# First rows and weights of the gated layer fetched during the expert stage

### What does this kernel compute?

```python
q_pool = q.reshape(4, 8, 576, 2, 64).mean(axis=3)
attn = softmax(q_pool @ k.T / 8)                    # k, v: (4, 8, 1152, 64)
x = (attn @ v).transpose(0, 2, 1, 3).reshape(2304, 512)

logits = x @ w_gate                                 # (512, 8)
e_idx = argmax(logits, axis=1)
gate_w = softmax(logits)[arange(N), e_idx]
eom = sigmoid(x @ w_output_gate)
for e in range(8):                                  # w1[e]: (512, 1024), w2[e]: (1024, 512)
    m = e_idx == e
    y[m] = gate_w[m, None] * eom[m, e, None] * (relu(x[m] @ w1[e]) @ w2[e])

g = y @ moe2_w_gate                                 # (512, 1536)
out = (g * sigmoid(g) * (y @ moe2_w_val)) @ moe2_w_out   # (1536, 512)
```

### Which lines change?

Three row tiles, three raw weight buffers and three output tiles of the gated layer now lie in one tensor, `kept`, which takes the place of half of `x_all` in the earlier stages. In the expert stage SyncE loads the first three weight pieces once the scatters are done. After its last weight split GpSimd reads the number of tiles in use into a register, waits until that many stores have landed, gathers the first three tiles of rows and scales them there; VectorE no longer scales them. The rows of `ys_dram` behind the first 2304 are set to zero during attention. In the gated stage the first waits, loads, gathers and scales are gone, and everything from the fourth piece and the fourth row tile on stays.

```diff
@@ -32,7 +32,8 @@
             return ctx.enter_context(nc.sbuf_tensor(name, shape, dt))
 
         self.ident = ident
-        self.x_all = sb("x_all", [P, NT * D])
+        self.x_half = [kept, sb("x_half1", [P, NT // 2 * D])]
+        self.x_tiles = [self.x_half[t // (NT // 2)][:, t % (NT // 2) * D:(t % (NT // 2) + 1) * D] for t in range(NT)]
         self.w16 = sb("w16", [P, DC * 2 * experts])
         self.w16_parts = sb("w16_parts", [P, DC * 4 * experts], F32R)
         self.stack16 = sb("stack16", [4 * experts, 2 * experts])
@@ -53,11 +54,12 @@
     def load_x(self, sp, i):
         t0, t1 = X_LOADS[i]
         D = self.x_dram.shape[1]
-        sp.dma_start(self.x_all[:, t0 * D:t1 * D].rearrange("p (t d) -> p t d", d=D),
+        half, tiles = self.x_half[t0 // (len(self.x_tiles) // 2)], len(self.x_tiles) // 2
+        sp.dma_start(half[:, t0 % tiles * D:(t0 % tiles + t1 - t0) * D].rearrange("p (t d) -> p t d", d=D),
                      self.x_dram.rearrange("(t p) d -> p t d", p=P)[:, t0:t1, :]).then_inc(self.x_loaded[i], 16)
 
 
-def attention(nc, q, k, v, w_gate, w_out_gate, w1, x_dram, xs_dram, shared):
+def attention(nc, q, k, v, w_gate, w_out_gate, w1, x_dram, xs_dram, ys_dram, shared):
 
 
 
...
@@ -319,6 +322,11 @@
                 sp.dma_start(xs_dram.rearrange("(t p) d -> p t d", p=P),
                              zeros[:, :].rearrange("p (o d) -> p o d", o=1).broadcast_to([P, n, 512])
                              ).then_inc(x_stored, 16)
+                tokens = x_dram.shape[0]
+                sp.dma_start(ys_dram[tokens:, :].rearrange("(t p) d -> p t d", p=P),
+                             zeros[:, :].rearrange("p (o d) -> p o d", o=1).broadcast_to([P, n - tokens // P, 512])
+                             ).then_inc(ys_zeroed, 16)
                 next_v(1)
                 next_kq(2)
                 next_kq(3)
@@ -347,6 +355,7 @@
                 for i in range(X_EARLY):
                     shared.load_x(sp, i)
 
+                sp.wait_ge(ys_zeroed, 16)
                 store(LAST - 1)
                 store(LAST)
 
...
@@ -901,6 +911,8 @@
         tile_ei = sb("tile_ei", [P, TILES], I32)
         up_i = sb("up_i", [P, E], I32)
         down_i = sb("down_i", [P, E], I32)
+        stores_f = sb("stores_f", [P, 2])
+        stores_i = sb("stores_i", [P, 1], I32)
 
         raw, raw_loaded = shared.raw_w, shared.raw_loaded
 
...
@@ -998,6 +1012,7 @@
                 xs = xs_dram.rearrange("(t p) d -> t p d", p=P)
                 ys = ys_dram.rearrange("(t p) d -> t p d", p=P)
                 sp.dma_start(xs_raw, xs[FIRST]).then_inc(xs_loaded, 16)
+                load_next(sp)
                 sp.wait_ge(y_ready, 1)
                 sp.dma_start(ys[0], y_sb).then_inc(y_stored, 16)
                 with sp.Fori(FIRST, TILES - 1) as i:
@@ -1040,11 +1055,26 @@
                             ).then_inc(gathered_x[i], 16)
                     nc.gpsimd.indirect_dma_start(
                         out=xs_dram, out_offset=bass.IndirectOffsetOnAxis(ap=slot_i[:, t:t + 1], axis=0),
-                        in_=x_all[:, t * D:(t + 1) * D], in_offset=None).then_inc(scattered, 16)
+                        in_=x_tiles[t], in_offset=None).then_inc(scattered, 16)
                 residues(1, 1, range(W1P, PIECES))
                 with pool.Fori(2, E, 2) as e:
                     residues(e, 0)
                     residues(e + 1, 1)
+                pool.wait_ge(tables_ready, 1)
+                used = pool.snap(pool.value_load(stores_i[0:1, 0:1], min_val=16 * E, max_val=16 * TILES))
+                pool.wait_ge(y_stored, used)
+                nc.gpsimd.tensor_tensor(stores_f[:, 1:2], ones_e[:, 0:1], ones_e[:, 0:1], ALU.add)
+                pool.wait_ge(coef_ready, 1)
+                for t in range(len(y_row)):
+                    nc.gpsimd.indirect_dma_start(
+                        out=y_row[t][:, :], out_offset=None, in_=ys_dram,
+                        in_offset=bass.IndirectOffsetOnAxis(ap=slot_i[:, t:t + 1], axis=0)
+                    ).then_inc(rows_gathered[t], 16)
+                for t in range(len(y_row)):
+                    pool.wait_ge(rows_gathered[t], 16)
+                    nc.gpsimd.tensor_scalar(y_row[t][:, :], y_row[t][:, :], coef[:, t:t + 1], None, ALU.mult
+                                            ).then_inc(rows_scaled, 1)
 
             @block.scalar
             def _(act):
@@ -1227,6 +1257,8 @@
                 link(nc.vector.tensor_scalar(tile_e[:, :], tile_e[:, :], float(E - 1), None, ALU.min))
                 link(nc.vector.tensor_copy(tile_ei[:, :], tile_e[:, :]))
 
+                link(nc.vector.tensor_scalar(stores_f[:, 0:1], cum[:, E - 1:E], 16.0, None, ALU.mult))
+                link(nc.vector.tensor_copy(stores_i[:, :], stores_f[:, 0:1]))
                 link(nc.vector.tensor_scalar(start[:, :], cum[:, :], float(FH), 1.0, ALU.mult, ALU.add))
                 link(nc.vector.tensor_copy(up_i[:, :], start[:, :]))
                 link(nc.vector.tensor_scalar(cum[:, :], cum[:, :], 1.0, None, ALU.add))
@@ -1243,7 +1275,7 @@
                 link(nc.vector.tensor_tensor(big[2][:, :], big[2][:, :], onehot[:, :], ALU.mult))
                 link(nc.vector.reduce_sum(small[3][:, :], by_e(big[2]), AX))
                 link(nc.vector.tensor_tensor(small[0][:, :], small[0][:, :], small[2][:, :], ALU.mult))
-                link(nc.vector.tensor_tensor(coef[:, :], small[0][:, :], small[3][:, :], ALU.mult))
+                nc.vector.tensor_tensor(coef[:, :], small[0][:, :], small[3][:, :], ALU.mult).then_inc(coef_ready, 1)
 
                 def xs_parts(i, bank=TX[0]):
 
...
@@ -1457,13 +1489,29 @@
                 down(TILES - 1)
 
 
-def swiglu(nc, w_gate, w_val, w_out, ys_dram, y_stored, slot_i, coef, ident, out):
+def swiglu_piece(w_gate, w_val, w_out, n):
+    fc, which = n // 3, n % 3
+    if which < 2:
+        return (w_gate, w_val)[which].rearrange("(c p) (g m) -> g p c m", p=P, m=P)[fc], True
+    return w_out.rearrange("(g p) d -> g p d", p=P)[fc], False
+def load_swiglu_piece(sp, weights, raw, raw_loaded, n):
+    src, by_chunk = swiglu_piece(*weights, n)
+    dst = raw[n % 3]
+    sp.dma_start(dst.rearrange("p (c m) -> p c m", m=P) if by_chunk else dst, src).then_inc(raw_loaded[n % 3], 16)
+def swiglu(nc, w_gate, w_val, w_out, ys_dram, y_stored, slot_i, coef, kept, y_row, rows_scaled, raw, raw_loaded, ident,
+           out):
 
 
 
     N, D = out.shape
     F = w_gate.shape[1]
-    BT = 3
+    BT = len(y_row)
     BLOCKS = N // (BT * P)
     Y_STORES = ys_dram.shape[0] // P
     BC = BT * P
...
@@ -1488,26 +1536,22 @@
         wg = [sb(f"wg{i}", [P, FC * DC * P], F32R) for i in range(2)]
         wv = [sb(f"wv{i}", [P, FC * DC * P], F32R) for i in range(2)]
         wo = [sb(f"wo{i}", [P, FC * D], F32R) for i in range(2)]
-        y_row = [sb(f"y_row{i}", [P, D]) for i in range(BT)]
         xt_hi = [sb(f"mxt_hi{i}", [P, DC * BC], F32R) for i in range(2)]
         xt_lo = [sb(f"mxt_lo{i}", [P, DC * BC], F32R) for i in range(2)]
         a_hi = [sb(f"a_hi{i}", [P, BC], F32R) for i in range(HR)]
         a_lo = [sb(f"a_lo{i}", [P, BC], F32R) for i in range(HR)]
-        raw = [sb(f"raw_m{i}", [P, D]) for i in range(3)]
         silu = [sb(f"silu{i}", [P, BC]) for i in range(2)]
         act_f = [sb(f"act_f{i}", [P, BC]) for i in range(2)]
-        o_row = [sb(f"o_row{i}", [P, D]) for i in range(BT)]
+        o_row = [kept[:, t * D:(t + 1) * D] for t in (0, 7, 8)]
 
         G = [ps(f"ps_g{i}", 512) for i in range(2)]
         V = [ps(f"ps_v{i}", 512) for i in range(2)]
         O = [ps(f"ps_out{i}", 512) for i in range(BT)]
         T = ps("ps_turn", 512)
 
-        raw_loaded = [sem(f"m_raw_loaded{i}") for i in range(3)]
         w_hi_done = sem("m_hi_done")
         w_ready = sem("m_ready")
         gathered = [sem(f"gathered{i}") for i in range(BT)]
-        first_scaled = sem("first_scaled")
         scaled = sem("scaled")
         turned = sem("turned")
         xt_hi_done = sem("xt_hi_done")
...
@@ -1552,15 +1592,11 @@
             @block.sync
             def _(sp):
 
+                for n in range(3, PIECES):
+                    sp.wait_ge(w_ready, n - 2)
+                    load_swiglu_piece(sp, (w_gate, w_val, w_out), raw, raw_loaded, n)
                 sp.wait_ge(y_stored, 16 * Y_STORES)
-                for n in range(PIECES):
-                    src, _, by_chunk = piece(n)
-                    if n >= 3:
-                        sp.wait_ge(w_ready, n - 2)
-                    dst = raw[n % 3][:, :]
-                    sp.dma_start(dst.rearrange("p (c m) -> p c m", m=P) if by_chunk else dst, src
-                                 ).then_inc(raw_loaded[n % 3], 16)
                 rows = out.rearrange("(t p) d -> t p d", p=P)
                 with sp.Fori(0, BLOCKS) as b:
                     for t in range(BT):
@@ -1574,11 +1610,10 @@
             def _(pool):
 
                 pool.wait_ge(y_stored, 16 * Y_STORES)
```

(57 more changed lines are left out.)

### What does the profiler show before the change?

The page is one execution under the profiler, slowest core; times in us unless marked ns, Lnnn a source line. Parts: engine busy times, 40 slices in busy tenths (PEclk is TensorE's granted clock), DMA queues, the critical chain, the costliest instruction groups (busy, mean ns, idle before and its releaser), DMA issues.

```text
span 1528.9 us, 25832 instructions
## 1 busy us (share of the span) xinstructions
PE 1423.7 (93%) x8085; PEld 1234.6 (81%) x8086; DVE 856.1 (56%) x1603; ACT 685.2 (45%) x1635; POOL 500.0 (33%) x336
## 2 busy tenths in 40 slices
PE   4999999999999999974897999996999999999998
PEld 3788888888888888753786788885999999999997
DVE  4787787777777778856343344453643232323222
ACT  4888888888888887751214301101521111111111
POOL 2844444444444422057729702202201010110000
PEclk8999999999999999996998999998999999999999
DMA  7221111111111121145527612113521010000000
GB/s 254 89 69 50 48 51 54 54 54 54 54 54 54 54 65 56 50 152 201 192 96 231 222 41 96 55 41 106 157 68 35 7 35 7 34 7 21 0 21 21
DMA packets 86122, 115.16 MB, mean 75 GB/s; under 512 B 8768, under 2 KB 47680, under 8 KB 86080
## 3 DMA queue, kind: packets, MB, share of 16 engines
q1 hardware_dynamic: 70160, 72.66, 15.1%
q10 hardware_dynamic: 12880, 31.99, 6.2%
q0 software_dynamic: 3040, 9.96, 1.9%
HBM read 87.33 MB, written 27.26 MB: 75 GB/s over the span
## 4 chain that ended last, share of the span: by engine, by line
PE 44%; POOL 5%; issue 5%; DVE 2%; DMA 1%; ACT 0%; SPq 0%; DVEq 0%; POOLq 0%
POOL w_parts L1024 4%; PE ps_g L1729 3%; PE ps_g L1731 3%; PE ps_g L1730 3%; PE ps_out L1746 3%; PE ps_out L1745 3%; PE ps_v L1731 3%; PE ps_v L1730 3%; PE ps_v L1729 3%; PE ps_out L1744 3%; PE ps_y L1427 2%; PE ps_y L1429 2%; PE ps_y L1428 2%; PE ps_h L1402 2%; PE ps_h L1404 2%
## 5 line engine op out<-in xcount | busy, mean ns | idle before, releaser
L639 DVE TENSOR_TENSOR p_lo<-ps_t,p_hi 128x512 fp32r<-128x512 f32 (+1 forms) x336 | 221.2, 670 | 82.0 <-ACT p_hi L500 78.7
L500 ACT ACTIVATE p_hi<-ps_t 128x512 fp32r<-128x512 f32 (+1 forms) x336 | 193.3, 585 | 73.0 <-PE ps_t L688 71.1
L564 DVE TENSOR_REDUCE maxima<-ps_s 128x1 f32<-128x512 f32 x288 | 196.4, 683 | 34.2 <-PE ps_s L795 32.1
L1024 POOL TENSOR_TENSOR w_parts<-raw_w,w_parts 128x1024 fp32r<-128x1024 f32 x64 | 150.9, 2394 | 186.9 <-ACT w_parts L1079 186.7
L524 ACT ACTIVATE probs<-ps_s,neg_max 128x512 f32<-128x512 f32 x288 | 200.1, 695 | 15.6 <-DVE neg_max L577 15.5
L688 PE MATMUL ps_t<-ident,probs 128*128 128x128 f32 x1296 | 191.5, 273 | 0.0
L688 PEld LDWEIGHTS ps_t<-ident,probs 128*128 128x128 f32 x1296 | 156.6, 140 | 33.3
L1620 ACT ACTIVATE silu<-ps_g 128x384 f32<-128x384 f32 x72 | 35.4, 491 | 315.2 <-PE ps_g L1731 315.2
L795 PE MATMUL ps_s<-kq_t 128*128 128x512 f32 x512 | 169.6, 413 | 4.2 <-ACT probs L524 2.3
L1079 ACT ACTIVATE w_parts<-raw_w 128x1024 fp32r<-128x1024 f32 x64 | 66.9, 1058 | 218.4 <-PE ps_h L1404 104.9
L1673 DVE TENSOR_TENSOR silu<-ps_g,silu 128x384 f32<-128x384 f32 x72 | 40.1, 557 | 210.9 <-ACT silu L1620 210.9
(11 more groups left out here) (194 smaller groups left out, 3233.5 us busy)
## 6 DMA issues: line engine op xcount, KB each, us to landing
raw_w<-in_moe_w ACTq DMA_DIRECT2D x61, 512.0 KB, 3.7
raw_k<-in_k SPq DMA_DIRECT2D x16, 576.0 KB, 4.0
raw_v<-in_v SPq DMA_DIRECT2D x16, 576.0 KB, 3.8
raw_q<-in_q SPq DMA_DIRECT2D x32, 256.0 KB, 4.0
x_by_slot<-zeros SPq DMA_DIRECT2D x1, 6400.0 KB, 20.1
y_by_slot<-x_out SPq DMA_DIRECT2D x25, 256.0 KB, 2.0
x_all<-x_by_slot SPq DMA_DIRECT2D x23, 256.0 KB, 2.7
out<-o_row SPq DMA_DIRECT2D x18, 256.0 KB, 2.2
```

Source lines behind the costliest of these rows:

```text
L500: nc.scalar.activation(p_hi[m % PT][:, 0:w], T[ring(kind, j)][:, 0:w], ACT.Copy).then_inc(hi_ready, 1)
L564: nc.vector.reduce_max(maxima[:, 3 * tile + h:3 * tile + h + 1], S[(2 * tile + h) % SR][:, :], AX).then_inc(max_done, 1)
L639: nc.vector.tensor_tensor(p_lo[m % PT][:, 0:w], t[:, 0:w], p_hi[m % PT][:, 0:w].bitcast(F32), ALU.subtract).then_inc(t_free_dve, 1)
L1024: nc.gpsimd.tensor_tensor(w_part(n, parity, 1, at, PIECE), raw[j % RAW][:, :], w_part(n, parity, 0, at, PIECE).bitcast(F32), ALU.subtract) ...
```

### How long did it take before?

| | us |
|---|---|
| median of 3 runs | 1537.81 |
| lowest, highest | 1533.62, 1538.85 |
| the profiled execution, span of its trace | 1528.9 |
| TensorE busy | 1423.7 (93%) |
| TensorE weight loads busy (overlap the matmuls) | 1234.6 (81%) |
| VectorE busy | 856.1 (56%) |
| ScalarE busy | 685.2 (45%) |
| GpSimd busy | 500.0 (33%) |
| mean DMA rate over the span | 75 GB/s |

### What did the forecast say?

The prediction took a chain between the expert and gated stages, not an engine, as the bound. 9 us earlier, less 1 us for weights and 0.5 us for the zero store, gave 7.5 us less: 1530.3 us, range 1526.0 to 1535.0.

### What happened to the run time?

Change in run time: -0.43%.

The changed kernel took 1529.31 us, the median of 13 executions from 1526.04 us up; the kernel before took 1534.69 us, also of 13. The ratio is 0.9957 with a 95% interval of 0.9945 to 0.9970, that is 4.6 to 8.4 us less. The forecast was 1530.3 us, with 7.5 us less as the sum.

What follows compares the result with a forecast made beforehand.

Steps and rivals of the forecast that it cites:

- The change lets the gated layer start from the last tile's copy, 9 us earlier: Between expert and gated stage: first gate matmul about 5 us after the last expert tile's copy, at 1057.5, 9 us earlier.
- About two idle tiles cover gathers and scaling: End of the expert stage: about two tiles without tokens hide gathering and scaling of the first rows, about 10 us.
- 1 us given back for weights of the second and third column: Start of the gated stage: these weights now have less lead, which takes 1 us off the gain.
- 0.5 us for the new store of zeros, ahead of a load that GpSimd already waited 5.1 us for, though TensorE was not waiting for GpSimd: At the kernel's start: 1.8 MB of zeros queued ahead of a load takes 0.5 us off the gain.
- Slower, 1542 us, if no tile is idle: Stage boundary: gathers stay exposed and the zero store delays the second pair by 4 to 5 us; slower had chance 0.04.
- The sum of 7.5 us: Whole kernel: 9 us earlier at the crossing, less 1 us for weights and 0.5 us for the zero store.

### Why was the prediction right, and where it missed?

The main cause of the outcome: the way from the last expert matmul to the first gate matmul became 9 to 10 us shorter, because the first three row tiles are gathered and scaled while two expert tiles without tokens are computed, and the first weights lie ready. What shows it is that taking either part away takes its share of the gain, and that the times follow the traces. The table has one trace for each kernel and counts from the start of the last expert matmul. The middle columns go up to the first gate matmul and up to the last matmul of the kernel.

| kernel | to the first gate matmul, us | to the last matmul, us | against before, us | measured against before, us (95%) |
|---|---|---|---|---|
| before (two traces), before with two VectorE instructions more, before with the store of zeros | 15.2, 14.7, 15.7, 16.6 | 472.5, 472.1, 473.1, 473.9 | 0 | 0 |
| changed kernel | 5.8 | 465.1 | -7.8 | -6.6 (-8.4 to -4.6) |
| changed, constant 23 instead of the register | 5.8 | 464.9 | -8.0 | -8.9 (-11.8 to -6.0) |
| changed, first weights loaded late | 9.2 | 469.2 | -3.7 | -4.1 (-6.4 to -1.8) |
| changed, gathers wait for all 25 stores | 18.8 | 478.4 | +5.5 | +6.6 (+4.3 to +9.1) |

The fourth column is the third less the mean of its first row, 472.9; the last is the ratio times 1535 us. What follows the last expert matmul gives every one of the four times within its interval. With the gathers exposed, the change makes the kernel slower than before.

Point by point:

- "The change lets the gated layer start from the last tile's copy, 9 us earlier": right. The first turn was forecast about 1 us behind the copy and the first gate matmul about 5; they came 0.8 and 4.7 us behind it.
- "About two idle tiles cover gathers and scaling": right, two of 25, and the rows were ready 12 us ahead. The count was read from when the last expert's weights were taken. It depends on the inputs: with the gathers held back until all 25 stores had landed, which is what happens with no idle tile, the kernel took 1543.13 us.
- "1 us given back for weights of the second and third column": the wait is real and was sized too small. From the first gate matmul to the first of the third column it is 8.8 us in four traces with the old crossing, 10.7 in the changed kernel and 10.4 with GpSimd waiting for a constant 23 tiles instead of the count in a register, so 1.9 and 1.7 us are lost. With the constant the granted clock was 1.00 and TensorE waited 1.45 us for the split of the third column's weights. In the changed kernel's trace the granted clock fell to 0.73 between 1065 and 1070 us, after TensorE had idled; the slow matmuls filled the time in which these weights were on their way, and 0.3 us of waiting for them was left. The Trainium skill, TensorE: Matmul & The Clock Gate, Part 1, says that the default state is throttled and activity releases it; the traces here agree: with the weights late, 5.8 us idle were followed by a clock of 0.50 and a matmul every 0.32 us instead of 0.17.
- "0.5 us for the new store of zeros, ahead of a load that GpSimd already waited 5.1 us for, though TensorE was not waiting for GpSimd": missed. Alone the store cost 3.2 us (0.5 to 6.0). Two steps failed. The wait of 5.1 us was read for the wrong load: it is for the first pair's values and was over at 8.66 us, while the store is issued at 18.8. And TensorE's absence from the list of waits was taken as slack without its size. What the store delays are the second pair's queries: they came 6.0 us later than in the trace of the kernel before that began alike, and TensorE then waited 2.4 us for their split. The Trainium skill, DMA: Bandwidth & Descriptors, Queues, rings and completion order, says that on each DMA engine descriptors are consumed in ring order; in the trace the loads behind the store did come later, by 4.4 us at the issue of the next keys.
- "Slower, 1542 us, if no tile is idle": the condition is not met with these inputs, but forced by the wait for all stores it did give a slower kernel, 1.0043, 1543.13 us.

The sum of 7.5 us set 9 us at the crossing against 1 us for weights and 0.5 for the store. The traces have 9.7 us at the crossing (5.8 against a mean of 15.5) and 1.7 to 1.9 lost behind it, and the run gave 6.6. That the sum came so near is in part luck, as its errors have opposite signs; so is the nearness of the time, 1530.3 against 1529.31 us, for it was counted down from 1537.81 us, the median of three executions, and the kernel before then measured 1534.69. How much of the store's 3.2 us is lost in the changed kernel is open. Added in full to the fourth column it would put two of the four times outside their intervals, that with the constant and that with the late weights.

What was not resolved: VectorE stops for 7.6 to 10.3 us during the first expert tile, in seven of eight traces, with and without the change. Nothing in the traces names its releaser. The one trace without it is the first of the kernel before, and it has the shortest way from the first transpose of the expert stage to the last expert matmul, 392.0 us. With the stop that way took from 394.4 to 404.0 us, so the stop may be why this trace was only 1 us from the changed kernel's while the medians are 5.4 apart, but it is not all that varies there. Two more VectorE instructions ahead of it changed the time by no more than 1.5 us to the slow side.

### What carries over to other kernels?

Where padded tiles are computed in any case, work that needs only the filled ones can start behind the last filled one; count the padding that the inputs leave before counting on it, since the same code without it was slower than not doing it. A stage boundary is a fork: removing one arm (here the rows) leaves the other (the weights, 3.4 us more to the first gate matmul), so price each alone. A stage that starts earlier finds its next inputs less far along: here 1.7 to 1.9 us of the gain went to the third column's weights, and a slow clock in the same stretch hid that wait in one trace. A small transfer put early into a queue costs what stands behind it, not what it moves: look where in time a wait lies before charging it with a new transfer, follow every later load of that queue to its consumer, and do not take an engine that waits for nothing as one with slack.

### What did the runs show of the hardware?

- VectorE can stand still for up to 10.3 us with no releaser in the records, at the same place in seven of eight traces of nearly the same code. The span of the one trace without it was 5 us under that of a second trace of the same kernel (1528.9 and 1534.0 us).
- The issue of a transfer on SyncE's queue behind the 6.4 MB store took 11.0 to 11.2 us in all eight traces, whatever was issued there (11.00 and 11.16 us for the values in two traces of the kernel before, 11.09 for the zeros in the changed one), and SyncE's next issue began only after it: the wait moves to whatever comes next.
- The same kernel starts at two speeds: 13.6 us or 12.5 us of TensorE busy time between 20 and 40 us, at a granted clock of 0.74 or 0.91. With the store of zeros TensorE then waits 2.4 and 2.6 us for GpSimd in the two traces of the second kind, and 0, 0 and 0.6 us in the three of the first.
- Idle times of 1.5 and 2.4 us close together were followed by a granted clock of 0.73 over the next full 5 us in one trace, and by 1.00 in another with the same idle times.
